# First three inverses by halves, raw weights in two lots, and r loaded by ACT's queue in the first slots

## The chip, the cores and the metric

One NeuronCore of a Trainium2 chip runs the whole program. The metric is the device time of one execution in microseconds (us). A core has five engines that run on their own and wait for each other by semaphores: PE (TensorE, matmuls into PSUM), DVE (VectorE), ACT (ScalarE), POOL (GpSimd) and SP, which here only issues DMAs. ACT issues DMAs too, in its own order of instructions; issues are written SPq and ACTq.

## The reference

Three layers follow each other. The first is a recurrence over 768 steps for 4 batches x 8 heads with a 40x40 state, the second a gated layer on 3072 tokens (320 to 1536 to 320), the third another one (320 to 2048 to 320).

```
for t in range(S):                       # S = 768, batch 4, heads 8, head_dim 40
    y[:, :, t] = einsum('bhd,bhde->bhe', rt, state)
    Sa = einsum('bhde,bhe->bhd', state, at)
    state = state * wt[:, :, None, :] - einsum('bhd,bhe->bhde', Sa, bt) + einsum('bhd,bhe->bhde', vt, kt)
x  = y as (tokens, 320)
x  = (sigmoid(x @ w_gate) * (x @ w_val)) @ w_out          # d_ff 1536
h  = x @ w_in2;  out = (h * sigmoid(1.702 * h)) @ w_out2  # d_ff 2048
```

## The kernel before

**The recurrence in chunks.** The 768 steps are cut into NC = 24 chunks of C = 32 steps; the 4 batches x 32 steps fill the 128 partitions. Within a chunk the recurrence becomes a triangular system of 32x32 for each head and batch. Its inverse is needed as `xt` before `L541` (pe_u) can run. G = 2 chunks share one inversion, so there are 12 inversions, n = 0 to 11, each over 16 (chunk, head) columns: `lc` (ACT, L788) collects the negated matrices, DVE turns them into `ws` (L967, semaphore `turned`), `ws` is solved by substitution, and DVE turns the solution into `xt` (L979, semaphore `xt_out`).

**Substitution.** `substitute` (L173 to L182) takes, for each column j from 1 to 30, one product into a scratch (L179) and one sum into `ws` (L182), each on (31 - j) x j elements per partition. POOL does this. For the first three inversions (`SPLIT = 3`) POOL stops before column `SHARED = 18` and DVE does columns 18 to 30 with `xt`'s other buffer as scratch, inside its own slot (L971 to L977).

**Slots.** All five engines loop over the same SLOTS, c = -8 to 24. Slot c works on chunk c (v, r, state, output) and on the front part of chunk ca = c + 4 (scaling of a and b/k by the decays, transposes, `lkt`). Inversion m is solved by POOL in slots 2m - 2 and 2m - 1 and used first in slot 2m. On PE a slot is, in order: `L515` and `L524` (p, with `lkt` and `state`), `L532` (eight turns of `state`, after `y_out` of the chunk before), `L541` (u), transposes (`L419`), for c < 4 the spread of the inverse decays (`L494`), `L573`, `L585` (pe_lkb), `L616` (pe_wc), `L628` (svu), `L639` (rs) and `L650` (y). `L515`, `L524`, `L541`, `L573`, `L585`, `L628`, `L639` and `L650` are 64 small matmuls each. On DVE: the reciprocal of the decays, `wide_vu` (L923), the sum into `state` (L932), the mask into `lkt` (L941), the decay of `state` (L945), the scans of w (`turn_w`), the split of x into `x_l`, the mask into `svu` (L962), the turns for the inversion, and `y_nat` (L984). Every engine takes its instructions strictly in the written order.

**The spread.** Up to chunk 8 PE spreads `winv` into PSUM banks 4 and 5 or 6 and 7 in turn, and DVE multiplies; from chunk 9 (`BY_PE`) SP's DMAs spread it and POOL multiplies (L361).

**The gated layer inside the slots.** From slot BEGIN = 5 on, three units (here(c, 0), (c, 1), (c, 2)) of the gated layer run in each slot: PE `gate` (L430 to L434), ACT sigmoid (L672), PE `val`, DVE product (L829), ACT `h_hi` (L679), DVE `h_lo` (L835), PE `contract` (L476 to L481). Each of its fp32 matmuls is made of three in fp32r with high and low parts of weights and inputs. For the first 12 units the weights are split on the chip from raw ones (ACT L706, L715, L716; DVE L860, L866, L867), stored to DRAM by SP, and read back later. `load_raw(g)` (L721 to L733) loads the raw weights of two units with seven DMAs on ACT's queue: gate three, value three, output one. It is called at the end of slots 0 and 1 for g = 0 and 1, and after the split of each even unit n = 0, 2, 4, 6 for g = 2 to 5, where it first waits for DVE's splits (`gv_lo`, `wo_lo`).

**The loads.** SP issues w, r, v, a, k and b for each chunk. r (L258 to L263) takes eight DMAs a chunk, into a buffer of two chunks; SP issues r(c + 1) in its pass c between w(c + 7) and v(c + 2).

Of the kernel before, what the change touches and what calls it, by code (L numbers as in the profile page):

```python
# [4 lines left out]
def whole(nc, ctx, ps, r, k, v, w, a, b, w_gate, w_val, w_out, w_in2, w_out2, out, gv_t, wo_t, x2_t, x2_out, stage, x2_stored, moe):  # L5
# [19 lines left out]
    SHARED, SPLIT = 18, 3  # L25
# [51 lines left out]
    ws = sb("ws", [T, 2, C, C])  # L77
# [3 lines left out]
    both = sb("both", [T, 2, 2, C])  # L81
# [6 lines left out]
    EXPAND, ACC = 4, (5, 6, 7)  # L88

# [6 lines left out]
    consts, cleared, steps, late_steps = sem("consts"), sem("cleared"), sem("steps"), sem("late_steps")  # L96
# [8 lines left out]
    s_added, s_done = sem("s_added"), sem("s_done")  # L105
    lc_out, turned, solved, xt_out = sem("lc_out"), sem("turned"), sem("solved"), sem("xt_out")
# [21 lines left out]
    def spread_bank(n):  # L128
        return EXPAND + n % 2 * BP
# [65 lines left out]
    def load_kb(eng, n):  # L195
        upto(eng, pe_y, n - KEPT + 1)
        upto(eng, kb_scaled, n - 2)
        for i in range(B):
            eng.dma_start(by_head(nat_kb[k_rows(i), n % KEPT, i // 2]), steps_of(k, i, n)).then_inc(ld_kb[n % 3], 16)
            eng.dma_start(by_head(nat_kb[b_rows(i), n % KEPT, i // 2]), steps_of(b, i, n)).then_inc(ld_kb[n % 3], 16)  # L200

    @block.sync
    def _(sp):
# [82 lines left out]
        load_r(0)  # L286
# [33 lines left out]
    def _(pool):  # L320
# [42 lines left out]
        for c in SLOTS:  # L363

            n = c // G + 1
            part = c % G
            inverts = 0 <= n < NB
            if inverts:
# [6 lines left out]
                js = list(range(1, SHARED if n < SPLIT else C - 1))[part * PER:(part + 1) * PER]  # L375
                early = n < SPLIT and part == G - 1

            def solve(js):
                substitute(g, ws[:, n % 2], tmp, own, steps, js)

            def done():
                if n < SPLIT:
                    own(2 * SHARED - 1)
                    pool.sem_inc(steps, 2 * (C - 1 - SHARED))
                own(STEPS)
                pool.sem_inc(solved, 1)

            if inverts and early:
                solve(js)
                done()  # L390
            if real(c + LEAD + 1):
                scale_a(c + LEAD + 1)
            if inverts and not early:
# [11 lines left out]
    def _(pe):  # L405
# [80 lines left out]
        def spread_winv(n):  # L486

            if real(n) and n < BY_PE:
                if n == 0:
                    pe.wait_ge(both_made, 1)  # L490
                pe.wait_ge(winv_out, n + 1)
                upto(pe, kb_scaled, n - 1)
                for i in range(BP):
                    ins = mm(ps[:, spread_bank(n) + i, 0:HD], both[half(i)].rearrange("p a b c -> p (a b c)"), winv[half(i), n % 2], start=True, stop=True)  # L494
                ins.then_inc(pe_spread, 1)

        pe.wait_ge(consts, 1)
        pe.wait_ge(cleared, 1)
        for c in SLOTS:
# [76 lines left out]
            if real(ca):  # L576
# [10 lines left out]
                ins.then_inc(pe_lkb, 1)  # L587
            if real(c):
# [20 lines left out]
            if real(ca):  # L609
# [7 lines left out]
                ins.then_inc(pe_wc, 1)  # L617
            val(here(c, 1))
            if real(c):
# [10 lines left out]
                ins.then_inc(pe_svu, 1)  # L630
            gate(here(c, 2))
# [32 lines left out]
    def _(act):  # L664
# [28 lines left out]
        def split(n):  # L693
# [23 lines left out]
            if n >= 0 and n % 2 == 0:  # L717
                load_raw(n // 2 + 2)

        def load_raw(g):  # L720
# [7 lines left out]
            for m, x in enumerate((w_gate, w_val)):  # L728
                dst = raw_tile(g, m)
                act.dma_start(dst[:, 0:2], x[0:2 * T, cols].rearrange("(k p) c -> p k c", p=T)).then_inc(raw_gv[g % 2], 16)  # L730
                for rows in (slice(0, REST), slice(T - REST, T)):
                    act.dma_start(dst[rows, 2], x[2 * T:, cols]).then_inc(raw_gv[g % 2], 16)
            act.dma_start(raw_o[:, g % 2], w_out[cols].rearrange("(f p) c -> p f c", p=T)).then_inc(raw_wo[g % 2], 16)  # L733
# [13 lines left out]
        for c in SLOTS:  # L747
# [50 lines left out]
            if 0 <= c < 2:  # L798
                load_raw(c)
# [11 lines left out]
    def _(dve):  # L811
# [62 lines left out]

        def turn_w(n):
# [22 lines left out]
        for i in range(4):  # L898
            ins = vec.memset(ps[:, i], 0.0)
# [5 lines left out]
        vec.tensor_tensor(both[:], low_rows, high_rows, ALU.add).then_inc(both_made, 1)  # L905
        for c in SLOTS:
# [30 lines left out]
            scale_kb(ca + 1)  # L937
            if real(ca):
# [29 lines left out]
            if c % G == G - 1 and 0 <= c // G + 1 < NB:  # L968
                m = c // G + 1
                dve.wait_ge(solved, m + 1)  # L970
                if m < SPLIT:  # L971
                    def own(n):
                        if n > 2 * SHARED - 1:
                            dve.wait_ge(late_steps, m * 2 * (C - 1 - SHARED) + n - (2 * SHARED - 1))
                    upto(dve, pe_u, m * G)
                    substitute(vec, ws[:, m % 2], xt[:, (m + 1) % 2], own, late_steps, range(SHARED, C - 1))
                    own(2 * (C - 1) - 1)  # L977
# [354 lines left out]
```

## Time and profile before

| | us |
|---|---|
| median of 3 runs (1219.36 to 1223.1) | 1223.01 |
| the profiled execution | 1225.4 |
| its span, from which all rows are read | 1223.3 |

| engine | busy us | share of the span |
|---|---|---|
| PE | 1092.2 | 89% |
| DVE | 602.3 | 49% |
| POOL | 479.7 | 39% |
| ACT | 437.6 | 36% |

```profile
PE   4535667788998999999999999998999999999998
DVE  7586577446754555555543333234344343434343
PEclk8676668888999999999999999999999999999999
DMA  6434213764476666666654454489201010100000
```

Each digit is the busy share of one of 40 equal slices of the span (30.6 us each) in tenths; PEclk is the clock that TensorE was granted, in tenths of full speed. The raw weight transfers took 3.0 to 7.0 us (median 3.9) from issue to landing. "issue" in the rows is time in which an engine waited for nothing that the profile shows. Matmul durations overlap; the distance between two starts is what one costs.

### The profile page before, as it was taken

Reading aid. Unit: us, or ns where it says so; the run is one execution under the profiler, and the core shown is the slowest. Engines: PE = TensorE matmul, PEld = TensorE weight load, DVE = VectorE, ACT = ScalarE, POOL = GpSimd, SP = SyncE. Lnnn points to the kernel's source line nnn. Section 1 sums busy time; section 2 is a strip of 40 time slices with the busy share of each in tenths; the row PEclk is TensorE's granted clock in tenths of the full one; section 3 lists DMA queues with packets and bytes.
Section 4 is the critical chain, followed back from the end, with each engine's and each line's share of the span. In section 5 each row is a group of like instructions: output and inputs, shape, how many; then the busy total and the mean of one; then the engine's idle time right before and its main releaser. Section 6 shows DMA issues by size and latency. Waiting matters only on the chain.

```text
span 1223.3 us, 39704 instructions
## 1 busy us (share of the span) xinstructions
PE 1092.2 (89%) x17196; PEld 906.1 (74%) x17196; DVE 602.3 (49%) x896; ACT 437.6 (36%) x738; POOL 479.7 (39%) x746
## 2 busy tenths in 40 slices
PE   4535667788998999999999999998999999999998
PEld 2434556566777777777777777777899999999997
DVE  7586577446754555555543333234344343434343
ACT  3422324334543344333433222234333333333332
POOL 2763327573565767666775800045201010100000
PEclk8676668888999999999999999999999999999999
DMA  6434213764476666666654454489201010100000
GB/s 99 61 62 96 33 23 85 205 194 142 138 191 176 158 159 172 171 182 161 166 174 133 130 148 143 147 279 321 72 26 48 1 47 0 47 0 21 0 21 21
DMA packets 207006, 136.15 MB, mean 111 GB/s; under 512 B 166017, under 2 KB 184193, under 8 KB 206849
## 3 DMA queue, kind: packets, MB, share of 16 engines
q1 hardware_dynamic: 194592, 126.33, 38.8%
q10 hardware_dynamic: 12256, 7.51, 2.3%
q8 instruction: 126, 2.06, 0.7%
q14 instruction: 32, 0.25, 0.1%
HBM read 107.61 MB, written 21.23 MB: 105 GB/s over the span
## 4 chain that ended last, share of the span: by engine, by line
PE 77%; DVE 8%; issue 4%; ACT 4%; POOL 3%; DMA 2%; ACTq 2%; SPq 1%; DVEq 0%; POOLq 0%
PE ps L430 6%; PE ps L419 6%; PE ps L1195 5%; PE ps L1194 5%; PE ps L1193 5%; PE ps L432 5%; PE ps L431 4%; PE ps L1213 4%; PE ps L1212 4%; PE ps L1214 4%; PE ps L476 2%; PE ps L433 2%; PE ps L434 2%; PE ps L478 2%; PE ps L477 2%
## 5 line engine op out<-in xcount | busy, mean ns | idle before, releaser
L182 POOL TENSOR_TENSOR ws<-ws,tmp 128x84 f32<-128x84 f32 (+10 forms) x321 | 188.0, 586 | 25.1
L179 POOL TENSOR_TENSOR tmp<-ws 128x84 f32<-128x84 f32 (+10 forms) x321 | 179.1, 558 | 22.6
L430 PE MATMUL ps<-x_a,gv 128*128 128x512 f32 x288 | 128.4, 446 | 28.4 <-ACT pair L672 17.0
L1030 POOL CAST x_a<-x_in 128x1536 f32 (+1 forms) x6 | 8.8, 1470 | 321.6 <-PE ps L1216 190.6
L1275 DVE TENSOR_TENSOR g<-pair,ps 128x512 f32<-128x512 f32 x96 | 66.0, 688 | 134.7 <-ACT pair L1254 134.7
L1195 PE MATMUL ps<-wo_hi,gv 128*128 128x320 f32 x384 | 118.7, 309 | 0.0
L1194 PE MATMUL ps<-wo_lo,gv 128*128 128x320 f32 x384 | 118.5, 309 | 0.0
L1193 PE MATMUL ps<-wo_hi,gv 128*128 128x320 f32 x384 | 118.2, 308 | 0.0
L432 PE MATMUL ps<-x_a,gv 128*128 128x512 f32 x288 | 116.2, 404 | 0.0
L431 PE MATMUL ps<-x_l,gv 128*128 128x512 f32 x288 | 115.8, 402 | 0.0
L1254 ACT ACTIVATE pair<-ps 128x512 f32<-128x512 f32 x96 | 57.5, 599 | 147.5 <-PE ps L1216 147.5
L829 DVE TENSOR_TENSOR pair<-pair,ps 128x512 f32<-128x512 f32 x72 | 49.5, 688 | 109.9 <-PE ps L434 95.3
L1263 DVE TENSOR_TENSOR gv<-g,gv 128x512 fp32r<-128x512 f32 x96 | 70.6, 735 | 65.9 <-ACT gv L1242 65.9
L679 ACT CAST h_hi<-pair 128x512 fp32r<-128x512 f32 x72 | 44.7, 621 | 161.4 <-DVE pair L829 161.0
L430 PEld LDWEIGHTS ps<-x_a,gv 128*128 128x128 f32 x288 | 55.7, 193 | 44.5 <-issue 21.4
L835 DVE TENSOR_TENSOR h_lo<-pair,h_hi 128x512 fp32r<-128x512 f32 x72 | 63.0, 876 | 47.5 <-ACT h_hi L679 47.5
L1242 ACT CAST gv<-g 128x512 fp32r<-128x512 f32 x96 | 59.5, 620 | 72.6 <-DVE g L1275 72.6
L672 ACT ACTIVATE pair<-ps 128x512 f32<-128x512 f32 x72 | 43.0, 597 | 113.8 <-PE ps L434 82.4
L1213 PE MATMUL ps<-x_l,wi_hi 128*128 (+1 forms) x192 | 75.8, 395 | 0.0
L1212 PE MATMUL ps<-x_a,wi_hi 128*128 (+1 forms) x192 | 75.6, 394 | 0.0
L1193 PEld LDWEIGHTS ps<-wo_hi,gv 128*128 128x128 f32 x384 | 72.1, 188 | 3.7
L1194 PEld LDWEIGHTS ps<-wo_lo,gv 128*128 128x128 f32 x384 | 72.1, 188 | 3.7
(133 smaller groups left out, 2330.9 us busy)
## 6 DMA issues: line engine op xcount, KB each, us to landing
gv<-gv_t SPq DMA_DIRECT2D x60, 768.0 KB, 6.0
wo<-wo_t SPq DMA_DIRECT2D x60, 320.0 KB, 3.5
gv_t<-gv SPq DMA_DIRECT2D x12, 768.0 KB, 4.2
winv_kb<-winv SPq DMA_DIRECT2D x120, 40.0 KB
nat_w<-w_dram SPq DMA_DIRECT2D x96, 40.0 KB, 2.4
nat_v<-v_dram SPq DMA_DIRECT2D x192, 20.0 KB, 2.0
nat_r<-r_dram SPq DMA_DIRECT2D x192, 20.0 KB, 3.4
wo_t<-wo SPq DMA_DIRECT2D x12, 320.0 KB, 4.6
```

Source lines behind the costliest of these rows:

```text
L179: engine.tensor_tensor(tmp[:, 0:below, 0:j], ws[:, j + 1:C, j:j + 1].to_broadcast([T, below, j]), ws[:, j:j + 1, 0:j].to_broadcast([T, bel ...
L182: engine.tensor_tensor(ws[:, j + 1:C, 0:j], ws[:, j + 1:C, 0:j], tmp[:, 0:below, 0:j], ALU.add).then_inc(step, 1)
L419: ins = turn(ps[0:W2, bank, i * T:(i + 1) * T], cols[:, i * 2 * HW:i * 2 * HW + W2], ident[:])
L430: mm(out, hi[:, cols], x_a[:, at0, m], start=m == 0, stop=False)
L431: mm(out, hi[:, cols], x_l[:, at0, m], start=False, stop=False)
L432: mm(out, lo[:, cols], x_a[:, at0, m], start=False, stop=False)
L1193: mm(acc, g_hi[:, f % HB, rows], wo_hi[:, f], start=(f == 0), stop=False)
L1194: mm(acc, g_hi[:, f % HB, rows], wo_lo[:, f], start=False, stop=False)
L1195: ins = mm(acc, g_lo[:, f % HB, rows], wo_hi[:, f], start=False, stop=(f == NF - 1))
L1212: mm(h, wi_hi[:, k, cols], xa[k], start=(k == 0), stop=False)
L1213: mm(h, wi_hi[:, k, cols], xl[k], start=False, stop=False)
L1263: nc.vector.tensor_tensor(g_lo[:, f % HB], g[:, f % 2], g_hi[:, f % HB].bitcast(F32), ALU.subtract).then_inc(s["lo_done"], 1)
```

## The change

Three things are changed, and PSUM banks are moved to make room for them.

1. **Inversions 0, 1 and 2 by halves.** The 32x32 triangle is cut in two 16x16 triangles and a lower-left 16x16 corner. POOL clears the corner in `ws`, and solves both triangles at once (`substitute_halves`, j = 1 to 14, two instructions each, 2 x (15 - j) x j elements), all in the first of the two slots. DVE turns the result twice (`turn_halves`): into `xt[m]`, and with a strided read into the other `xt` buffer. PE multiplies `lkt` by the second (`half1`, 64 small matmuls, PSUM bank 6), DVE masks and copies that into `corner`, PE multiplies again (`half2`, 64 small matmuls, bank 7), and DVE adds it into `xt` (`join`), which then posts `xt_out`. This happens in slots -1, 1 and 3. DVE no longer does columns 18 to 30. `scale_a` now comes before POOL's wait for `turned` in these slots, and after the first columns in later ones. The spread of the decays uses banks 4 and 5 alone, and DVE's start clears one more bank and makes `later`.
2. **Raw weights in two lots.** `load_raw(g, m)`: m = 0 is gate (three DMAs) after the even unit, m = 1 is value and output (four DMAs) after the odd one; g = 0 and 1 are spread over slots 0 to 3.
3. **r on ACT's queue** in slots 0 to 4: `load_r(act, c + 1)`, right after the copy of `wc` and ahead of `lc`. From slot 5 on SP issues it as before.

```
+    def substitute_halves(engine, n, tmp, own, step):
+        at0 = n % 2 * C * C
+        d = ws_all[:, at0:at0 + 2 * (HC * C + HC)].rearrange("p (x y) -> p x y", x=2)[:, :, 0:HC * C].rearrange("p x (t s) -> p x t s", s=C)
+        for j in range(1, HC - 1):
+            below = HC - 1 - j
+            size = [T, 2, below, j]
...
+            own(2 * j - 1)
+            engine.tensor_tensor(part, d[:, :, j + 1:HC, j:j + 1].to_broadcast(size), d[:, :, j:j + 1, 0:j].to_broadcast(size), ALU.mult).then_inc(step, 1)
+            own(2 * j)
+            engine.tensor_tensor(d[:, :, j + 1:HC, 0:j], d[:, :, j + 1:HC, 0:j], part, ALU.add).then_inc(step, 1)
+    def halved(c):
+        m = c // G + 1
+        return m if c % G == G - 1 and 0 <= m < HALVES else None
# POOL
+            if first_ones:
+                scale_a(c + LEAD + 1)
                 if part == 0:
                     pool.wait_ge(turned, n + 1)
+                    if first_ones:
+                        g.memset(ws[:, n % 2, HC:, 0:HC], 0.0)
...
+            if first_ones and part == 0:
+                substitute_halves(g, n, tmp, own, steps)
+                own(2 * (HC - 1) - 1)
+                pool.sem_inc(steps, 2 * (C - HC))
+                done()
# PE
-                upto(pe, kb_scaled, n - 1)
+                upto(pe, kb_scaled, n)
+        def half1(m):
+            pe.wait_ge(half_turned, m + 1)
+            for q in range(G * H):
+                n, h = m * G + q // H, q % H
+                for i in range(B):
+                    ins = mm(ps[b_rows(i), HALF1, q * HC:(q + 1) * HC], lkt[b_rows(i), n % LEAD, h % Z, i // 2 * J + h // Z],
+                             xt[b_rows(i), (m + 1) % 2, 0:HC, q], start=True, stop=True)
+            ins.then_inc(pe_half1, 1)
+        def half2(m):
+            pe.wait_ge(corner_out, m + 1)
+            for q in range(G * H):
+                for i in range(B):
+                    upper = slice(b_rows(i).start, b_rows(i).start + HC)
+                    ins = mm(ps[upper, HALF2, q * HC:(q + 1) * HC], corner[b_rows(i), q], xt[b_rows(i), m % 2, HC:, q], start=True, stop=True)
+            ins.then_inc(pe_half2, 1)
...
+            if c < 0:                      # after pe_lkb; for c >= 0 after pe_wc
+                half1(halved(c))
...
+            if c >= 0:                     # after pe_svu; for c < 0 after pe_wc
+                half2(halved(c))
# ACT
-            if n >= 0 and n % 2 == 0:
-                load_raw(n // 2 + 2)
+            if n >= 0:
+                load_raw(n // 2 + 2, n % 2)
...
                 copy(wc[:, ca % WCN], ps[0:W2, Y1, 3 * T:3 * T + B * J].rearrange("p (j i) -> p i j", j=J)).then_inc(wc_out, 1)
+            if 0 <= c < BEGIN:
+                load_r(act, c + 1)
             result(late(here(c, 1)))
...
-            if 0 <= c < 2:
-                load_raw(c)
+            if 0 <= c < 4:
+                load_raw(c // 2, c % 2)
# DVE
+        def turn_halves(m):                # c < 0: after scale_kb; c >= 0: after the decay of state
+                dve.wait_ge(solved, m + 1)
+                upto(dve, pe_u, m * G)
+                vec.transpose(flat(xt[:, m % 2]), flat(ws[:, m % 2]))
+                vec.transpose(xt[:, (m + 1) % 2], ws[:, m % 2].rearrange("p t s -> p s t")).then_inc(half_turned, 1)
+        def corners(m):                    # c < 0: after the decay; c >= 0: ahead of svu
+                dve.wait_ge(pe_half1, m + 1)
+                vec.tensor_tensor(corner, ps[:, HALF1, 0:G * H * HC].rearrange("p (q s) -> p q s", s=HC),
+                                  later[:].unsqueeze(2).to_broadcast([T, G * H, HC]), ALU.mult).then_inc(corner_out, 1)
+        def join(m):                       # c < 0: after corners; c >= 0: after svu
+                dve.wait_ge(pe_half2, m + 1)
+                x = xt[:, m % 2, HC:, 0:G * H].rearrange("p t q -> p q t")
+                vec.tensor_tensor(x, x, ps[:, HALF2, 0:G * H * HC].rearrange("p (q t) -> p q t", t=HC), ALU.add).then_inc(xt_out, 1)
...
-                if m < SPLIT:
-                    upto(dve, pe_u, m * G)
-                    substitute(vec, ws[:, m % 2], xt[:, (m + 1) % 2], own, late_steps, range(SHARED, C - 1))
```

## Rows read from the trace of the kernel before

**Rows 1.** Stretches: length; PE, PEld, DVE, ACT, POOL busy (count); clock; DMA share, GB/s.
```profile
97.14:129.73 32.59, 16.15 (x568) 13.11 (x569) 26.23 (x44) 7.98 (x13) 17.04 (x32) 0.66 0.45 84
150.68:180.04 29.36, 17.43 (x568) 13.96 (x569) 22.66 (x44) 8.07 (x13) 6.99 (x16) 0.62 0.13 20
202.82:245.05 42.23, 32.20 (x628) 24.96 (x628) 22.59 (x36) 14.98 (x31) 27.17 (x47) 0.87 0.65 189
245.05:282.60 37.55, 32.02 (x636) 25.28 (x637) 20.07 (x34) 15.61 (x31) 23.66 (x32) 0.88 0.55 157
282.60:318.45 35.85, 32.42 (x636) 25.26 (x636) 23.84 (x35) 15.12 (x31) 17.15 (x33) 0.90 0.57 163
411.57:440.88 29.31, 29.16 (x636) 23.23 (x636) 17.71 (x23) 11.72 (x19) 20.26 (x38) 1.00 0.67 169
```

**Rows 2.** Waits of PE, 76 to 182 us: total us, times, longest.
```profile
PE ps L532 <- DVE y_nat L988: 19.5, 2, 10.8
PE ps L541 <- DVE xt L979: 16.3, 1, 16.3
```

**Rows 3.** Groups of DVE, 60.37 to 76.1 us: busy, mean ns, idle before.
```profile
L182 DVE TENSOR_TENSOR ws<-ws,xt 128x234 f32<-128x234 f32 (+12 forms) x13 | 7.2, 553 | 0.4
L179 DVE TENSOR_TENSOR xt<-ws 128x234 f32<-128x234 f32 (+12 forms) x13 | 6.4, 493 | 0.4
...
L979 DVE STREAM_TRANSPOSE xt<-ws 128x1024 f32<-128x1024 f32 x1 | 1.2, 1246 | 0.0
```

**Rows 4.** Timeline of POOL, inversion 0: start, duration (us), instruction.
```profile
37.12 0.25 POOL L179 TENSOR_TENSOR tmp<-ws 128x30 f32<-128x30 f32 x1
...
40.10 0.37 POOL L179 TENSOR_TENSOR tmp<-ws 128x108 f32<-128x108 f32 x1
...
41.04 0.45 POOL L179 TENSOR_TENSOR tmp<-ws 128x130 f32<-128x130 f32 x1
```

**Rows 5.** Timeline of DVE (slots -1, 1) and PE (slot 0); in brackets idle before.
```profile
54.79 0.69 DVE L941 TENSOR_TENSOR lkt<-ps,mask 128x512 f32<-128x512 f32 x1 [3.99 <-PE ps L585]
...
104.05 0.81 DVE L945 TENSOR_TENSOR state<-state,wc 104x640 f32<-104x640 f32 x1
...
76.26 1.30 PE L541 MATMUL ps<-p_nat,xt 32*32 32x40 f32 x64 [16.30 <-DVE xt L979]
```

**Rows 6.** Timeline of PE in slots 0 to 2, stops marked issue.
```profile
92.11 0.89 PE L515 MATMUL ps<-nat_v,lkt 32*32 32x40 f32 x41 [2.86 <-issue]
...
96.03 1.07 PE L541 MATMUL ps<-p_nat,xt 32*32 32x40 f32 x49 [0.18 <-issue]
...
115.32 0.72 PE L524 MATMUL ps<-state,at 40*32 40x40 f32 x38 [3.00 <-issue]
```

**Rows 7.** The page's DMA queues: packets, MB, share of 16 engines.
```profile
q8 instruction: 126, 2.06, 0.7%
```

**Rows 8.** Timeline of SP's DMA issues: r.
```profile
36.42 4.25 SPq L263 DMA_DIRECT2D nat_r<-r_dram  x8
...
138.86 5.93 SPq L263 DMA_DIRECT2D nat_r<-r_dram  x8
```

**Rows 9.** Timelines of ACT and of PE in slot 4.
```profile
187.99 2.66 ACT L788 ACTIVATE lc<-lkt 32x256 f32<-32x256 f32 x4
...
194.07 1.29 PE L650 MATMUL ps<-nat_kb,svu 64*32 64x40 f32 x64 [2.29 <-DVE svu L962]
```

**Rows 10.** Timeline of ACT and its issues in slot 5, unit 0.
```profile
211.53 0.40 ACTq L730 DMA_DIRECT2D stage<-moe_w_gate_dram  x1
...
216.79 0.60 ACT L672 ACTIVATE pair<-ps 128x512 f32<-128x512 f32 x1 [7.90 <-issue]
```

**Rows 11.** Waits of PE, 202 to 320 us.
```profile
PE ps L430 <- ACT pair L672: 12.5, 3, 5.4
PE ps L541 <- ACT p_nat L752: 4.7, 1, 4.7
```

**Rows 12.** Table by stretch, behind the first sigmoid that came late.
```profile
218.00:227.00 9.00, 9.00 (x96) 6.53 (x98) 5.64 (x11) 5.92 (x14) 5.83 (x14) 0.50 0.56 155
```

More of the change, by code:

```diff
@@ L76, in whole @@
     lc = sb("lc", [T, C, C])
-    ws = sb("ws", [T, 2, C, C])
+    ws_all = sb("ws", [T, 2 * C * C + C])
+    ws = ws_all[:, 0:2 * C * C].rearrange("p (n t s) -> p n t s", n=2, s=C)
+    corner = moe["pair"][:, 1, 0:G * H * HC].rearrange("p (q s) -> p q s", s=HC)
+    later = sb("later", [T, 1])
     tmp = sb("tmp", [T, C, C])
@@ L95, in whole @@
     spread = [sem(f"spread{i}") for i in range(2)]
-    consts, cleared, steps, late_steps = sem("consts"), sem("cleared"), sem("steps"), sem("late_steps")
+    consts, cleared, steps, later_made = sem("consts"), sem("cleared"), sem("steps"), sem("later_made")
     w_turned, scanned, wex_out, winc_out, winv_out = (sem(n) for n in ("w_turned", "scanned", "wex_out", "winc_out", "winv_out"))
@@ L200, in load_kb, with load_r @@
             eng.dma_start(by_head(nat_kb[b_rows(i), n % KEPT, i // 2]), steps_of(b, i, n)).then_inc(ld_kb[n % 3], 16)
+    def load_r(eng, n):
+        if real(n):
+            upto(eng, pe_rt, n - 1)
+            for i in range(B):
+                for y in range(Y):
+                    eng.dma_start(nat_r[quarter(i), n % 2, y::2, 0:D], steps_of(r, i, n)[:, y * Q:(y + 1) * Q]).then_inc(ld_r[n % 2], 16)
     @block.sync
@@ L285, in _ @@
         load_v(0)
-        load_r(0)
+        load_r(sp, 0)
         load_w(5)
@@ L367, in _ @@
             inverts = 0 <= n < NB
+            first_ones = inverts and n < HALVES
+            if first_ones:
+                scale_a(c + LEAD + 1)
             if inverts:
@@ L373, in _ @@
                     pool.wait_ge(turned, n + 1)
+                    if first_ones:
+                        g.memset(ws[:, n % 2, HC:, 0:HC], 0.0)
                     g.memset(flat(ws[:, n % 2])[:, 0:C * C:C + 1], 1.0).then_inc(steps, 1)
-                js = list(range(1, SHARED if n < SPLIT else C - 1))[part * PER:(part + 1) * PER]
-                early = n < SPLIT and part == G - 1
+                js = list(range(1, C - 1))[part * PER:(part + 1) * PER]
             def solve(js):
@@ L381, in done @@
             def done():
-                if n < SPLIT:
-                    own(2 * SHARED - 1)
-                    pool.sem_inc(steps, 2 * (C - 1 - SHARED))
                 own(STEPS)
                 pool.sem_inc(solved, 1)
[L388 to L393, printed above, removed]
+            if inverts and not first_ones:
                 solve(js[0:PER // 2])
             if real(c + LEAD + 1):
+                if not first_ones:
+                    scale_a(c + LEAD + 1)
                 scale_kb(c + LEAD + 1)
-            if inverts and not early:
+            if inverts and not first_ones:
                 solve(js[PER // 2:])
@@ L617, in _ @@
                 ins.then_inc(pe_wc, 1)
+            if c >= 0:
+                half1(halved(c))
+            else:
+                half2(halved(c))
             val(here(c, 1))
@@ L630, in _ @@
                 ins.then_inc(pe_svu, 1)
+            if c >= 0:
+                half2(halved(c))
             gate(here(c, 2))
@@ L727, in load_raw @@
             cols = slice(2 * g * T, 2 * (g + 1) * T)
[L728 to L733, printed above, removed]
+            x, dst = (w_gate, w_val)[m], raw_tile(g, m)
+            act.dma_start(dst[:, 0:2], x[0:2 * T, cols].rearrange("(k p) c -> p k c", p=T)).then_inc(raw_gv[g % 2], 16)
+            for rows in (slice(0, REST), slice(T - REST, T)):
+                act.dma_start(dst[rows, 2], x[2 * T:, cols]).then_inc(raw_gv[g % 2], 16)
+            if m == 1:
+                act.dma_start(raw_o[:, g % 2], w_out[cols].rearrange("(f p) c -> p f c", p=T)).then_inc(raw_wo[g % 2], 16)
         def widen(n):
@@ L897, in _ @@
         vec.memset(first[:, :, 0:1], 1.0)
-        for i in range(4):
+        vec.memset(later[:], 1.0).then_inc(later_made, 1)
+        for i in (0, 1, 2, 3, HALF2):
             ins = vec.memset(ps[:, i], 0.0)
@@ L904, in _ @@
                                for i in range(2))
-        vec.tensor_tensor(both[:], low_rows, high_rows, ALU.add).then_inc(both_made, 1)
+        vec.tensor_tensor(both, low_rows, high_rows, ALU.add).then_inc(both_made, 1)
+        dve.wait_ge(later_made, 1)
+        vec.tensor_tensor(later[:], mask[:, HC:HC + 1], later[:], ALU.subtract).then_inc(later_made, 1)
         for c in SLOTS:
```

47 lines of the change are left out of this document (31 added, 16 removed).

## The prediction

> **What bounds the kernel now.** I read the granted clock and the busy lines of the page first (PE 89% busy, full clock from about 360 us on), then a table by stretch. I call "slot c" the pass of the loop over c, cut where the vector engine starts `wide_vu` of chunk c. A late slot of the gated layer takes 29.31 us at full clock with PE busy 29.16 of it [rows 1]: from there on only PE matters, and nothing in this diff touches it. The room is earlier, in two places.
>
> Place one, slots 0 to 4, ahead of the gated layer. The waits of PE there are 16.3 us for `xt` (the first inverse), and 19.5 us in two pieces for `y_nat`, which the vector engine could not make because it stood in the late steps of inverses 1 and 2 [rows 2]. Those late steps are 13 products and 13 sums on DVE, 6.4 + 7.2 us, and a turn of 1.2 us [rows 3]. Slots 1 and 3, which carry them, last 32.59 and 29.36 us with PE busy about half of it [rows 1].
>
> Place two, slots 5 to 7: 42.23, 37.55 and 35.85 us against 29.31 for the same work, 27.7 us too much [rows 1]. Four times there ACT issues seven DMAs for raw weights before it may run the next sigmoid: the first starts at 211.53, the sigmoid at 216.79, after 7.90 us in which ACT did nothing [rows 10]. PE stood 12.5 us for such sigmoids and 4.7 us for the `p_nat` behind one [rows 11]. After the first of them PE ran 9 us at clock 0.50, the 1.2 GHz level [rows 12].
>
> **First inverse (slot -1).** POOL: 28 instructions in place of 34, each on 28 to 112 elements. Three pairs of 30, 58 and 84 elements took 2.98 us (37.12 to 40.10), the pair of 108 took 0.94 [rows 4]. Fourteen pairs at 0.9 to 0.95 make 12.5 to 13.3 us; I take 12.8. POOL starts at about 37.2 (the `scale_a` between is moved ahead, a memset added, the DVE start-up is some 0.7 us longer through one more bank cleared and two small operations, and no DVE idle covers that), so it is done at about 50. DVE comes to the new turns at 50.80 + 0.7 (54.79 less the 3.99 it idled there) [rows 5]: no wait. The two turns, 1.25 each by the row of `xt` [rows 3], fit in that 3.99 us hole. The second reads with a stride that no row here shows; at twice the price it still fits.
>
> PE was ready for `xt` at 76.26 - 16.30 = 59.96 [rows 5]. Added ahead of it: the first 64 small matmuls (1.30 us, as the 64 of `L541` [rows 5]), 0.9 of them beside the DVE mask work, so 0.4; 0.5 for the corner on DVE; the second 64, 1.3; 0.7 start-up; about 1.0 of instruction supply (next). So `xt` is used at about 63.9: **-12.3 us**. Bounds: -9 if POOL needs three us more than its slack and supply is bad, -14 if supply costs nothing.
>
> **Supply of PE's instructions.** In dense stretches of small matmuls PE stops with no wait: 41 matmuls from 92.11, then 64, 8 and 15 more, and a new stop before 96.03: 128 matmuls in 3.92 us; elsewhere the stop is 3.00 us [rows 6]. The instruction queue moved 2.06 MB in 126 packets [rows 7], 16.3 KB each, for 17196 matmuls, that is some 136 matmuls each. I read this as one packet per 128 matmuls, at best every 3.9 us. The change adds 128 matmuls, one packet, to each of slots -1, 1 and 3, in the densest part. The Trainium skill (Runtime: NRT & Kernel Launch, Instruction fetch mechanics) says the fetch is hidden, because the sequencer dispatches more slowly than blocks are filled in; by that slots 1 and 3 would each be about 4 us shorter than I make them and slot -1 about 1. The stops in the rows speak against it.
>
> **Slots 1 and 3.** In slot 1 the decay of `state` on DVE ends at 104.05 + 0.81 = 104.86 [rows 5]. Then two turns, 2.5: 107.4. From there PE has 448 small matmuls to the end of `L524` (half1, svu, half2, rs, y, and two of the next slot): 3.5 packets at 3.92 = 13.7, less about 1.2 for what is already in: 119.9. The eight state turns at half clock and the 64 of `L541` add 3.1: 123.0. The slot is 25.9 long instead of 32.59, and a raw lot beside it costs some 0.7: **-6.0**. The DVE side is not later: ACT's `lc` ends some 4.5 us later through the r loads, at about 113.5, the turn into `ws` at 115, and pe_y is not ready before 116. What DVE no longer does is 13.6 us of steps; what is late next is PE's supply. Slot 3 by the same steps: 26.2 instead of 29.36, **-3.1**. Bounds for each: 5.0 us a packet (the 3.00 stop behind 38 + 64 + 26 matmuls) takes 4 off the gain; no supply cost adds 4. Slots 0 and 2 carry no inverse: -0.5 (a smaller raw burst in slot 0) and 0.
>
> **r on ACT's queue (slots 0 to 4).** Eight issues took 4.25 us on SP, 5.93 in a busy stretch [rows 8]. SP is freed of them, and nothing waits for SP there. On ACT they stand behind `wc`, and queued behind them are `lc`, `widen`, the weight splits and `p_nat`. In slots 0 to 3 that is covered: `p_nat` comes about 8 us after `wc`, and `lc` is not due before pe_y. r itself is due 12 us or more after its issue ends. In slot 4 there is no cover: `lc` starts at 187.99 and takes 2.66, the first split follows it at once, DVE's `gv` and then `svu` follow that, and PE's `L650` already stood 2.29 us for `svu` [rows 9]. So the whole issue time lands on the path: **+4.3** (0 if ACT works off its queue meanwhile, 5.9 at the dear row). The Trainium skill (DMA: Bandwidth & Descriptors, Issuing engines are not separate DMA queues) says the issue time that another queue saves is usually small beside the transfer. By that this move would be worth nothing and cost nothing, and the sum 4.3 less; the issue times of the rows are not small.
>
> **Raw weights in two lots.** Per event ACT issues three DMAs (gate) at the even unit and four (value, output) at the odd one. The seven took 216.79 - 211.53 = 5.26 [rows 10]; four sevenths are 3.0, and with the large output DMA among them 3.3. The wait for DVE's splits ahead of the issues stays. Four events at 3.3: -13.2 of the 17.2 us that PE stood [rows 11]; about 1 us per event stays. The rest of the 27.7 us, 10.5, is mostly PE at 1.2 GHz after each stop (means 0.87, 0.88, 0.90 in the three slots [rows 1]). PE stood 3 to 5 us before each drop; with 1 us I expect no drop: -10.0, bounds 0 and -10.5. The odd lot: ACT issues 3.3 us ahead of sigmoid(n+1). Where PE asks for that sigmoid late (units 3 and 5) it is hidden; in units 1 and 7 I take 0.5 each. POOL's inverse 3 ended 2 us before DVE asked for it; slot 5 is shorter by about 8 up to there but starts 4.3 later: 0.5. Together **-21.7** (-9 to -24).
>
> **Sum.** -12.3 - 0.5 - 6.0 - 3.1 + 4.3 - 21.7 = -39.3. From slot 8 on all shifts as one. The profiled execution took 1225.4 (span 1223.3), so 1186; the median of the runs shown is 1223.0, 2.4 lower. I state 1184, between the two bases.
>
> **Rivals.**
> (a) Supply and the POOL steps eat more: 5.0 us a packet, and 4-level access patterns that slow POOL's short operations. For: the 3.00 stop, and nothing shows such patterns. Against: quiet slots gave 3.9. +9: 1193. Chance 0.16.
> (b) The clock still drops after each shortened stop: +10: 1194. For: slots 1 and 3 have means of 0.66 and 0.62 [rows 1], in part beside stops of 1 to 3 us. Against: the dense gated stretch. 0.12.
> (c) The page's rule, supply is hidden: -9: 1175. 0.08. With free r issues too: 1171.
> (d) Slower than before: the second lot comes too late. It is issued at the odd unit and wanted at the next even one, a third of 29.31, 9.8 us, on; less 3.3 of issue it must land within 6.5. Each us over that is paid four times, and behind it stand splits, sigmoid and PE. It eats the whole gain from a landing of about 16 us on; at 18 the time is 1184 + 4 x 11.5 = 1230. For: the transfers meet the kept weights' stores in the same slots. Against: the raw transfers landed after 3.0 to 7.0 us (table of the profile). 0.03.
> (e) The change doesn't shorten the chain in the first slots (the halves wait for each other on three engines as long as the old steps took): +20: 1204. 0.06.
> My case: 0.53, own range 1176 to 1192. No difference: 0.02.
>
> **Numbers.** The range reaches over (a), (b) and (c): 1170 to 1200. A change under 0.3% could not be told from none; every case but (d) and a sliver is far beyond it: faster 0.95, same 0.02, slower 0.03.
>
> **What would show it.** Right: `xt` used first near 64 us; slots 1 and 3 near 26 us, with stops marked issue every 128 matmuls between half1 and `L524`; in slot 4 `lc` 4 us behind `wc`; in slots 5 to 7 ACT's issue stops near 4.5 us, PE's waits for the sigmoid under 1.5 each, and clock over 0.95. Wrong: ACT idle for raw weights, DVE idle for `solved`, or clock 0.5 in the gated slots.

## The result and the profile after

The changed kernel takes 1201.42 us (median of 4 runs, 1198.66 to 1205.1) against 1222.8 before: a ratio of 0.9842, interval 0.9809 to 0.9874. It gained 21.4 us where 39 were forecast, and lies 1.4 us above the range. The profiled execution took 1201.06 (before 1225.4), 24.3 less.

The page of the changed kernel: span, busy time by engine, the slices of PE and its granted clock, and the queue that brings instructions (packets, MB, share).

```profile
span 1199.4 us, 41164 instructions
PE 1096.5 (91%) x17964; PEld 912.1 (76%) x17964; DVE 572.6 (48%) x830; ACT 436.8 (36%) x738; POOL 449.6 (37%) x731
...
PE   3566876998999999999999999889999999999998
...
PEclk8566768999989999999999999999999999999999
...
q8 instruction: 132, 2.16, 0.8%
```

The slices of PE first reach 9 at the eighth, where they did at the eleventh before. And the PE line holds the first surprise: 17964 matmuls instead of 17196, so 768 more. The change adds six small products (two halves of three inversions) of 64 matmuls, 384 in the code. Each is two records.

The table by stretch of the changed kernel, slots 0, 1, 3, 4, 5, 6, 7 and 9, cut as before (columns of [rows 1]):

```profile
70.27:92.87 22.60, 15.61 (x565) 13.01 (x566) 9.59 (x15) 7.56 (x12) 6.50 (x18) 0.73 0.42 72
92.87:122.64 29.77, 19.88 (x824) 16.55 (x825) 15.24 (x21) 7.97 (x13) 8.21 (x23) 0.67 0.33 60
143.00:172.34 29.34, 21.07 (x824) 17.70 (x825) 15.46 (x22) 7.97 (x13) 6.64 (x16) 0.62 0.23 46
172.34:198.30 25.96, 16.40 (x572) 14.04 (x573) 14.97 (x22) 12.12 (x21) 18.48 (x26) 0.77 0.38 81
198.30:228.32 30.02, 27.57 (x628) 21.75 (x628) 23.02 (x36) 14.97 (x31) 21.77 (x40) 1.00 0.59 166
228.32:259.76 31.44, 29.69 (x640) 23.61 (x640) 21.74 (x33) 15.38 (x31) 17.84 (x24) 1.00 0.67 200
259.76:293.39 33.63, 30.34 (x634) 23.82 (x633) 23.75 (x37) 15.21 (x31) 21.12 (x41) 0.95 0.64 178
323.22:359.62 36.40, 32.39 (x636) 25.65 (x636) 17.32 (x26) 12.85 (x21) 22.48 (x43) 0.91 0.72 177
```

Slots 1 and 3 have 824 matmuls where [rows 1] had 568: 256 more, not 128. DVE's busy time there fell as planned, from 26.23 and 22.66 to 15.24 and 15.46. Slot 3 is no shorter (29.36 before). Slots 5 to 7 have the full clock in two of three and are 20.5 us shorter together (95.1 against 115.6).

Place by place, in us; a negative number is time saved:

| | forecast | measured | miss |
|---|---|---|---|
| start of slot 0 (78.07 before, 70.27 after) | -12.3 | -7.8 | 4.5 |
| slot 0 (19.1, 22.6) | -0.5 | +3.5 | 4.0 |
| slot 1 (32.6, 29.8) | -6.0 | -2.8 | 3.2 |
| slot 2 (21.0, 20.4) | 0 | -0.6 | -0.6 |
| slot 3 (29.4, 29.3) | -3.1 | 0.0 | 3.1 |
| slot 4 (22.8, 26.0) | +4.3 | +3.2 | -1.1 |
| slots 5 to 7 | -21.7 | -20.5 | 1.2 |
| slot 8 | 0 | +0.3 | 0.3 |
| slot 9 (34.3, 36.4) | 0 | +2.1 | 2.1 |
| all after it | 0 | -1.3 | -1.3 |

Nearly all of the miss is made before slot 4. The timeline of PE in the changed kernel's slot 1 (start, duration, engine, line, operation, count, then the idle time before it and what ended it) shows how:

```profile
102.98 1.27 PE L533 MATMUL ps<-xt,lkt 32*32 32x16 f32 x128 [2.28 <-DVE xt L942]
104.19 0.65 PE L685 MATMUL ps<-rt,vut 40*64 40x32 f32 x27
106.78 1.28 PE L685 MATMUL ps<-rt,vut 40*64 40x32 f32 x37 [1.94 <-issue]
107.99 0.94 PE L545 MATMUL ps<-xt,pair 32*16 32x16 f32 x91
111.34 0.50 PE L545 MATMUL ps<-xt,pair 32*16 32x16 f32 x37 [2.40 <-issue]
...
115.29 0.88 PE L709 MATMUL ps<-nat_kb,svu 64*32 64x40 f32 x38 [1.53 <-issue]
...
119.06 0.73 PE L575 MATMUL ps<-state,at 40*32 40x40 f32 x39 [1.25 <-issue]
```

`half1` (L533) is 128 records, `half2` (L545) is 91 + 37 = 128. And the stops marked issue come where they were expected: from 106.78 it is 37 + 91 = 128 records to the stop before 111.34, 4.56 us on; the next two follow after 127 each (the rows left out hold the others), at 115.29 (3.95) and 119.06 (3.77). The mechanism is the one of the forecast. The number of packets is not: two for each inversion instead of one. The page agrees: the instruction queue moved 132 packets where it had moved 126 [rows 7], six more for three inversions.

The Trainium skill (Runtime: NRT & Kernel Launch, Instruction fetch mechanics) has the fetch hidden behind the sequencer's own pace. These stops of 1.25 to 2.40 us in PE's sequence, at equal counts of matmuls, don't agree with that; nor does the second experiment.

ACT in the changed kernel's slots 4 and 5 (same columns; ACTq are its DMA issues):

```profile
180.03 4.11 ACTq L231 DMA_DIRECT2D nat_r<-r_dram  x7
184.24 2.57 ACT L849 ACTIVATE lc<-lkt 32x256 f32<-32x256 f32 x4 [4.07 <-issue]
...
205.54 0.43 ACTq L788 DMA_DIRECT2D stage<-moe_w_gate_dram  x1
206.00 1.16 ACTq L790 DMA_DIRECT2D stage<-moe_w_gate_dram  x2
207.27 0.60 ACT L731 ACTIVATE pair<-ps 128x512 f32<-128x512 f32 x1 [2.89 <-issue]
...
226.16 0.60 ACT L731 ACTIVATE pair<-ps 128x512 f32<-128x512 f32 x1 [4.02 <-issue]
```

In slot 4 `lc` waits 4.07 us behind the r loads, as forecast. In slot 5 the sigmoid (L731) starts 2.89 us after ACT's last work, where it was 7.90 [rows 10]; behind the larger lot it is 4.02. PE's waits between 172 and 360 us (total, times, longest) hold what is left of the old 12.5 and 4.7 us [rows 11]:

```profile
PE ps L709 <- DVE svu L1058: 8.5, 4, 6.7
PE ps L458 <- DVE pair L890: 4.9, 5, 2.5
PE ps L458 <- DMA gv<-gv_t: 2.1, 1, 2.1
PE ps L592 <- ACT p_nat L811: 1.3, 1, 1.3
PE ps L458 <- ACT pair L731: 1.3, 2, 1.0
```

The sigmoid keeps PE 1.3 us in two pieces. The 6.7 us for `svu` are slot 4: the r loads held `lc`, that held the split of the weights on ACT, that DVE's `gv`, and that `svu`.

### The profile page after: what moved, and what is told of

Same layout as the page of the kernel before. It is cut to its first block, busy times and chain, and to the rows that moved or that the text cites. A ratio compares the mean times of both kernels' runs of the same rounds, so it can differ in the third digit from the quotient of the medians.

```text
span 1199.4 us, 41164 instructions
## 1 busy us (share of the span) xinstructions
PE 1096.5 (91%) x17964; PEld 912.1 (76%) x17964; DVE 572.6 (48%) x830; ACT 436.8 (36%) x738; POOL 449.6 (37%) x731
## 4 chain that ended last, share of the span: by engine, by line
PE 74%; SPq 11%; issue 5%; DVE 5%; ACT 2%; POOL 1%; DMA 1%; ACTq 0%; DVEq 0%; POOLq 0%
PE ps L458 5%; PE ps L447 5%; PE ps L1286 5%; PE ps L1285 5%; PE ps L1284 5%; PE ps L460 4%; PE ps L459 4%; PE ps L1304 4%; PE ps L1303 4%; PE ps L1305 4%; SPq L287 2%; PE ps L504 2%; PE ps L506 2%; PE ps L505 2%; SPq L231 2%
## 5 line engine op out<-in xcount | busy, mean ns | idle before, releaser
L187 POOL TENSOR_TENSOR ws<-ws,tmp 128x30 f32<-128x30 f32 (+5 forms) x270 | 158.0, 585 | 21.2
L184 POOL TENSOR_TENSOR tmp<-ws 128x30 f32<-128x30 f32 (+5 forms) x270 | 148.2, 549 | 20.0
L458 PE MATMUL ps<-x_a,gv 128*128 128x512 f32 x288 | 125.3, 435 | 18.6 <-DVE pair L890 11.4
L460 PE MATMUL ps<-x_a,gv 128*128 128x512 f32 x288 | 113.7, 395 | 0.0
L459 PE MATMUL ps<-x_l,gv 128*128 128x512 f32 x288 | 113.3, 394 | 0.0
L890 DVE TENSOR_TENSOR pair<-pair,ps 128x512 f32<-128x512 f32 x72 | 49.5, 688 | 96.1 <-PE ps L462 87.6
L896 DVE TENSOR_TENSOR h_lo<-pair,h_hi 128x512 fp32r<-128x512 f32 x72 | 63.9, 888 | 48.2 <-ACT h_hi L738 48.2
L731 ACT ACTIVATE pair<-ps 128x512 f32<-128x512 f32 x72 | 43.0, 597 | 100.2 <-PE ps L462 81.1
```

What stands on the lines that cost most here:

```text
L184: engine.tensor_tensor(tmp[:, 0:below, 0:j], ws[:, j + 1:C, j:j + 1].to_broadcast([T, below, j]), ws[:, j:j + 1, 0:j].to_broadcast([T, bel ...
L187: engine.tensor_tensor(ws[:, j + 1:C, 0:j], ws[:, j + 1:C, 0:j], tmp[:, 0:below, 0:j], ALU.add).then_inc(step, 1)
L458: mm(out, hi[:, cols], x_a[:, at0, m], start=m == 0, stop=False)
L459: mm(out, hi[:, cols], x_l[:, at0, m], start=False, stop=False)
L460: mm(out, lo[:, cols], x_a[:, at0, m], start=False, stop=False)
```

## The experiments

The time of the kernel before differs by some us from chip to chip (medians of 1217.7 to 1223.3), so each ratio is taken against runs of it on the same chip. A difference of ratios is turned into us with 1222.

### One inversion by halves

```
-    HALVES, HC = 3, C // 2
+    HALVES, HC = 1, C // 2
```

POOL then solves inversions 1 and 2 in full, over two slots, and DVE helps it no more. That takes 512 records, four packets, out of slots 1 and 3.

> The changed kernel, but only inversion 0 goes by halves (HALVES = 1); POOL solves inversions 1 and 2 alone by all 30 columns, as it does later ones. DVE's late steps stay gone. Theory (supply): each fp32 matmul is two records, so the halves add 256 records, two packets of about 128, to each of slots -1, 1 and 3, and each packet costs at least 3.9 us in the dense part; without them slots 1 and 3 fall from 29.8 and 29.3 to about 21 to 22, near slot 2 (20.4): 1201 - 15 = 1186 us. POOL has 35 us of work and more than 40 us for each. Rival (POOL is then the bound): DVE waits for POOL's solution at the end of slots 1 and 3, and the slots stay at 27 or more: 1197 to 1205.

Measured: 1188.74 us, ratio 0.9734 (0.9685 to 0.9783), 13 us less than the changed kernel. Its table by stretch, slots 0, 1, 3 and 9:

```profile
68.92:92.48 23.56, 16.14 (x565) 13.21 (x566) 10.15 (x15) 7.58 (x12) 21.21 (x33) 0.72 0.46 74
92.48:115.31 22.83, 17.66 (x568) 14.32 (x569) 12.40 (x18) 8.01 (x13) 13.33 (x32) 0.65 0.41 75
135.68:156.97 21.29, 15.71 (x568) 12.68 (x569) 12.84 (x19) 7.94 (x13) 16.37 (x36) 0.74 0.29 60
304.02:341.91 37.89, 30.78 (x636) 24.36 (x636) 17.97 (x26) 12.82 (x21) 21.84 (x43) 0.95 0.76 180
```

Slots 1 and 3 last 22.8 and 21.3 us instead of 29.8 and 29.3: 15.0 us for four packets (with the hand-overs of the halves between the engines, which go too). Halves for inversions 1 and 2 were a loss beside this: what pays in slots 1 and 3 is to take the late steps off DVE, and POOL alone finishes these inversions in time (DVE's turns into `xt` at 110.52 and 152.16 wait for nothing).

### More matmuls in the first half product

Hand-overs and supply both went in the last run. Here only the matmuls grow, by one packet for each of the three inversions, and no wait is added. `half1` computes the same values twice:

```
-            for q in range(G * H):
+            for q in [*range(G * H), *range(G * H)]:
```

> The changed kernel with the first 64 matmuls of each half product done twice (same values, same bank): 128 records, one packet, more in slots -1, 1 and 3. Theory (supply): one more packet each at 3 to 4 us: +9 to +12 us, 1210 to 1213, with stops marked issue one more per slot. Rival (what costs is the hand-over between DVE and PE, not the number of matmuls): only the 1.3 us that 64 small matmuls take, +2 to +4, 1203 to 1205.

Measured: 1214.02 us, ratio 0.9918 (0.9882 to 0.9953), so 9.3 us more than the changed kernel by the ratios and 12.6 by the medians. Slots 1 and 3 in the table by stretch:

```profile
95.08:128.88 33.80, 22.01 (x952) 18.62 (x953) 15.25 (x21) 7.93 (x13) 8.44 (x23) 0.65 0.30 55
151.64:185.23 33.59, 23.02 (x952) 19.55 (x953) 15.23 (x21) 7.92 (x13) 6.63 (x16) 0.60 0.15 34
```

128 more records make slot 1 longer by 4.0 and slot 3 by 4.3 us, though PE is busy for only 2.1 and 2.0 us more. The 128 records of `half1` themselves lasted 1.27 in the changed kernel. In slot 1 PE stopped for issue five times (before 108.58, 113.29, 117.30, 121.26 and 125.31 us) where it had stopped four times. The price of a packet in these slots is shown by itself, and waiting between the engines is not what makes it. Slot -1 ended 2.5 us later and slot 2, which has no half, was 2.4 longer too; the cause of the latter is open.

### The parts alone

Three kernels with one part of the change each. The first has inversions by halves alone: `load_raw` as before, and

```
-            if c >= BEGIN:
-                load_r(sp, c + 1)
+            load_r(sp, c + 1)
```

> The kernel before with the halves alone; raw weights in one lot, r on SP. Theory: the halves shorten slots -1 to 3 by 4 to 8 us net and nothing later: 1215 to 1219. Rival (by the prediction's own steps): 21.9 us: 1201.

Measured: 1214.31 us, ratio 0.9943 (0.9912 to 0.9975), -7.0. Slots 1 and 3 are 31.7 and 28.8. In the profiled execution slot 5 starts 4.7 us earlier than before, and later slots gain too, against the theory: slots 5 to 9 are 42.1, 36.0, 33.8, 29.3 and 30.6, where they were 42.2, 37.6, 35.9, 29.5 and 34.3. Why slots 6, 7 and 9 are shorter is open.

The second has the raw weights in two lots alone, in the kernel before:

```
-            if n >= 0 and n % 2 == 0:
-                load_raw(n // 2 + 2)
+            if n >= 0:
+                load_raw(n // 2 + 2, n % 2)
```

> The kernel before with the raw weights in two lots alone. Theory: slots 5 to 7 lose what they lost in the changed kernel, 20.5 us, and nothing else moves: 1202 to 1203, so that this part alone is worth the whole change. Rival (the lots need the halves or r on ACT's queue to pay): above 1210.

Measured: 1211.71 us, ratio 0.9924 (0.9894 to 0.9954), -9.3, a miss by some 9 us: the median lies above 1210, where the rival had put it. Slots 5 to 7 of its profiled execution, which took 1207.0:

```profile
201.38:233.31 31.93, 28.23 (x628) 21.77 (x628) 22.93 (x36) 15.00 (x31) 21.49 (x36) 1.00 0.70 189
233.31:264.46 31.15, 29.36 (x636) 23.23 (x636) 19.97 (x33) 15.42 (x31) 18.36 (x31) 1.00 0.75 210
264.46:296.31 31.85, 29.60 (x636) 23.34 (x636) 23.16 (x35) 15.23 (x31) 22.03 (x37) 1.00 0.65 186
```

In that execution the part did what it should: 94.9 us against 115.6, -20.7. Part of it is given back in slot 9, which takes 37.2 instead of 34.3. The ten runs lie in two groups, four at 1206 to 1208 and six at 1210 to 1215, and the profile is of the lower one; what parts them is open, since one profile shows one execution only. So -20.7 is what the part did in one of the better executions, and the rival is not ruled out.

The third has r on ACT's queue alone, in the kernel before:

```
-            load_r(c + 1)
+            if c >= BEGIN:
+                load_r(sp, c + 1)
...
+            if 0 <= c < BEGIN:
+                load_r(act, c + 1)
```

> The kernel before with r on ACT's queue in slots 0 to 4 alone. Theory: slot 4 grows by the issue time of eight DMAs, 22.8 to 27, slots 0 to 3 change by less than 1 us each, and 1 to 2 us come back in slot 5 at most: 1223 to 1226. Rival (SP's queue held slots 0 to 3 up, and r off it shortens them): those slots fall by 2 us each and the time to 1218.

Measured: 1234.45 us, ratio 1.0087 (1.0056 to 1.0118), +10.6. Both theories missed: they put the cost in slot 4 alone, or expected a gain. Slots 1 and 4 in its table by stretch:

```profile
101.10:137.27 36.17, 16.29 (x568) 13.24 (x569) 26.23 (x44) 7.93 (x13) 17.04 (x32) 0.64 0.30 61
192.14:217.73 25.59, 16.17 (x572) 13.87 (x573) 14.56 (x21) 12.15 (x21) 17.29 (x24) 0.79 0.40 85
```

Slot 4 pays 2.8 us, and slots 0, 1 and 3 pay 4.0, 3.6 and 3.5. The timeline of its DVE in slot 1 names the wait:

```profile
116.58 1.25 DVE L970 STREAM_TRANSPOSE ws<-lc 128x1024 f32<-128x1024 f32 x1 [4.52 <-ACT lc L791]
```

The turn for the next inversion waits 4.52 us for `lc` (0.60 before), and in this kernel the late steps and `y_nat` follow it on DVE; PE waits 14.5 us for `y_nat` in this slot instead of 10.8. Slot 0 has no late steps. What grew there are PE's stops for issue, 6.1 us instead of 3.0, right after a stand of 16.27 us:

```profile
76.19 1.29 PE L542 MATMUL ps<-p_nat,xt 32*32 32x40 f32 x64 [16.27 <-DVE xt L982]
```

```profile
PE ps L516 <- issue: 2.5, 1, 2.5
PE ps L640 <- issue: 2.3, 1, 2.3
PE ps L542 <- issue: 1.3, 1, 1.3
```

The reason is open; the DMA engines were busier in that slot (a share of 0.48 against 0.37). Slots 5 to 7 give back 5.2 us. The first two parts alone sum to -16.3; with -19 for the whole change there is no cost of 10.6 left. With the late steps gone, the late `lc` of slots 1 and 3 has nothing behind it that PE waits for.

### r on ACT's queue in slots 0 to 3 only, with one inversion by halves

```
-            if c >= BEGIN:
+            if c >= BEGIN - 1:
                 load_r(sp, c + 1)
...
-            if 0 <= c < BEGIN:
+            if 0 <= c < BEGIN - 1:
                 load_r(act, c + 1)
```

> Inversion 0 alone by halves, and r on ACT's queue in slots 0 to 3 only; SP issues r(5) in slot 4. Theory: slot 4 falls from 26.5 to about 22.2 us (21.6 to 21.8 where SP issues r), the rest stays: 1188.7 - 4.3, 1184 to 1185 us. Rival (slot 4 is long for another reason, the shorter slots before it): slot 4 stays at 26 and the time at 1188.

Measured: 1185.78 us, ratio 0.9692 (0.9655 to 0.9728), 3.0 less than with r in slot 4 too by the medians, 5.1 by the ratios. Slot 4 went from 26.5 to 22.5: 3.9 us for this one load, near the +4.3 of the forecast.

### No inversion by halves

```
-    HALVES, HC = 3, C // 2
+    HALVES, HC = 0, C // 2
```

> The changed kernel with no inversion by halves (HALVES = 0): POOL solves all twelve alone, the raw lots and r on ACT's queue as changed. Theory (supply): the first inverse is about 8 us later (POOL 37 us for 30 columns: wide_vu of chunk 0 at 77 to 79 instead of 69), but PE enters slot 0 with its instructions fetched, so slot 0 takes 19 to 20 instead of 23.6: 4 to 6 us slower than e1, 1193 to 1195. Rival (slot 0 is long for another reason): slot 0 stays at 23, and the time is 1197 or more.

Measured: 1194.33 us, ratio 0.9782 (0.9734 to 0.9829). So the first inversion by halves is worth 5.6 us by the medians (5.9 by the ratios, whose intervals overlap a little), though slot 0 starts 10.5 us earlier with it (68.92 against 79.43). The rest is lost in slot 0 itself: it lasts 23.6 with it and 18.5 without. PE's waits in slot 0, first without any inversion by halves:

```profile
PE ps L566 <- issue: 1.1, 1, 1.1
```

and with the first one by halves:

```profile
PE ps L566 <- issue: 3.0, 1, 3.0
PE ps L698 <- issue: 2.3, 1, 2.3
...
PE ps L592 <- issue: 0.4, 1, 0.4
```

With one more stop of 0.3, 6.0 us of issue stops against 1.1: that is nearly the whole difference of 5.0. The timeline of PE without halves shows what came before:

```profile
77.62 1.29 PE L592 MATMUL ps<-p_nat,xt 32*32 32x40 f32 x64 [15.79 <-DVE xt L1070]
```

By the theory PE's next instructions were brought in while it stood 15.79 us for the first inverse, and without the stand the supply is late in the slot that follows. The time fits, but the other runs don't bear this out as the cause: after stands of 16.3 us slot 0 had 2.5 us of stops with the lots alone, 3.0 in the kernel before, and 6.1 with r on ACT's queue alone, as much as here without a stand. The first halves also put 256 more records ahead of slot 0; 128 more still, in the second experiment, left it at 22.3 us. What sets the stops of slot 0 stays open.

### More of POOL's steps ahead of its DMA wait

Slot 9 takes 38.0 us in the kernel with r on ACT's queue in slots 0 to 3. The timeline of DVE in slot 9 of the first experiment, which has the same slot 9 (37.9), says why:

```profile
331.29 1.25 DVE L1070 STREAM_TRANSPOSE xt<-ws 128x1024 f32<-128x1024 f32 x1 [5.88 <-POOLq L412]
```

DVE waits 5.88 us for POOL's `solved` of inversion 5. POOL itself had waited, in the changed kernel, in slots 8 and 9, for the spread decays that it needs for `scale_kb` (timeline of POOL in slot 8; in slot 9 the wait was 9.52 us):

```profile
305.79 1.56 POOL L386 TENSOR_TENSOR nat_kb<-nat_kb,winv_kb 128x640 f32<-128x640 f32 x1 [10.88 <-DMA winv_kb<-winv]
```

It could do more columns in that time. To the kernel with r on ACT in slots 0 to 3:

```
+            before_kb = 11
             if inverts and not first_ones:
-                solve(js[0:PER // 2])
+                solve(js[0:before_kb])
...
-                solve(js[PER // 2:])
+                solve(js[before_kb:])
```

> e5 with POOL doing 11 columns instead of 7 ahead of scale_a and scale_kb. Theory: slot 9 takes 37.9 us because POOL's inversion 5 comes 5.9 us late, after 20 us of waits for winv_kb in slots 8 and 9; with more columns ahead of the wait those shrink, and slot 9 falls to 31 to 33: 1179 to 1181 us. Rival (then a and kb come late for PE): slots from 5 on grow by 1 us or more each, 1190 or more.

Measured: 1180.9 us, ratio 0.9667 (0.9632 to 0.9702), 4.9 us less by the medians and 3.1 by the ratios. Slot 9 in its table by stretch, 38.0 to 32.3 us and at full clock:

```profile
302.36:334.67 32.31, 29.53 (x636) 23.34 (x636) 18.50 (x25) 12.94 (x21) 17.59 (x37) 1.00 0.69 180
```

The same turn of DVE now waits 1.31 us.

### r back on SP's queue

Twice: in the kernel just told, and in the changed kernel. Both have `load_r(sp, c + 1)` in every slot and no `load_r(act, ...)`.

> e8 with all of r on SP's queue. Theory: r on ACT's queue is worth 1 to 2 us in each of slots 0 to 2 once DVE's late steps are gone (slots 0 to 2 were 23.8, 31.7, 22.0 with the halves and r on SP, 22.6, 29.8, 20.4 in the changed kernel): 1184 to 1186 against 1180.9. Rival (ACT's issues cost there what they save on SP): within 2 us of e8, 1179 to 1183.

Measured: 1174.56 us, ratio 0.9653 (0.9615 to 0.9691) against 0.9667: the same within the intervals, as the rival had it; the theory, 3 to 5 us more, missed. It is the fastest kernel of the study, 3.5% under the kernel before and 2% under the changed one, by the ratios. In the profiled executions slots 0, 1 and 3 are 1.8, 2.7 and 2.0 us shorter than with r on ACT's queue and slot 8 is 2.1 longer; the lower median stands beside a lower one of the kernel before on that chip (1217.7 against 1223.3), and the ratios differ by less than their intervals. Its slot 1 lasts 19.5 us.

> The changed kernel with all of r on SP's queue; halves and lots as changed. Theory: slot 4 gives back 4.2 us (26.0 to 21.8), slots 0 to 3 lose 1 to 2 each: net 0 to 2, 1199 to 1203. Rival (by the run with r on ACT's queue alone, 10 us slower than the kernel before): r on ACT costs in every slot, and 6 us or more come back: 1195 or less.

Measured: 1199.62 us, ratio 0.9852 (0.9815 to 0.989) against 0.9842: no difference. Slot 4 is back at 21.9 (26.0), slots 1 and 2 are 0.7 and 1.3 longer, slots 0 and 3 are 0.4 and 0.6 shorter, slots 5 to 7 together 1.1 shorter, and the profiled executions differ by 2.2 us in all. Beside the other two parts, r on ACT's queue is worth nothing that can be measured.

## Why the prediction was right and where it failed

**The step that failed: the size of the supply term.** The forecast said that the change "adds 128 matmuls, one packet, to each of slots -1, 1 and 3", and counted 448 small matmuls from `half1` to the end of `L524`. It counted `half1` and `half2` as 64 each, from the code, and set them beside records, of which `L541` has 64. But `L541` has 64 records because each of its 32 fp32 matmuls is two. (The 64 that stand in the description of the kernel for `L515` to `L650` are such records, and those for `half1` and `half2` are calls in the code.) The half products are 128 records each, two packets for an inversion. That is one packet too few, some 4 us, in each of slots -1, 1 and 3. The misses there are 4.5, 3.2 and 3.1; in slot -1 the stops account for 3.4 (next), so the count stands behind some 9.7 of the 15.0 by which the profiled execution missed. A row could have told: matmuls of before by line, divided by the calls that the loop makes.

**Slot -1 (-12.3, measured -7.8).** POOL was right: fourteen pairs took 12.7 us, from 38.56 to 51.27, for a forecast of 12.8. The strided turn took 1.92 us, the other 1.23, and both fit in. Supply was put at 1.0: PE stopped 0.64 us within `half1`, 1.74 within `half2` and 2.00 within `L575`, and `xt` was used at 68.91 instead of 63.9. Those stops make 3.4 of the 5.0. The start made 1.1: PE came to `L636` at 54.62, 1.8 us later than to `L585` before (52.79), where 0.7 was forecast. Up to 1.3 of the 1.8 can be chance, since the kernel with the lots alone, whose start is that of before, used `xt` at 77.55 instead of 76.26. The other 0.5 I can't place.

**Slot 0 (-0.5, measured +3.5).** Not foreseen. In the changed kernel the issue stops of slot 0 are 5.6 us against 3.0 before, which is 2.6 of the 3.5. The pair of runs with and without the first halves shows 4.9 us more of them with the halves. That the stand of 16 us had been the time in which PE's instructions came in is argued and not shown: the run with r on ACT's queue alone had that stand and 6.1 us of stops.

**Slots 1 and 3 (-6.0 and -3.1, measured -2.8 and 0.0).** What DVE loses and where PE is bound was right (`half1` started 10.1 us into slot 1, for a forecast of 10.3); the failed count is enough for the size. It follows too that the plan was not the best use of these slots: one packet more than forecast eats the gain of slot 3, and POOL alone does better.

**Slot 4 (+4.3, measured +3.2).** Right, chain and all: `lc` 4.07 us late, then the splits, `gv`, `svu`. The forecast that slots 0 to 3 cover the same issue was right for this kernel. In the kernel before, r on ACT's queue cost 10.6 us: in slots 1 and 3 the late steps stood behind `lc`, and slot 0 had longer stops. The cover was one part of the change doing another a service.

**Raw weights in two lots (-21.7, measured -20.5).** Right in place and, in the profiled execution, in size: issue stops of 2.89 and 4.02, PE's waits for the sigmoid 1.3 us in all, clock 1.00, 1.00 and 0.95. The 10.0 that I gave to the clock came as 9.0 (PE's busy time in the three slots fell from 96.6 to 87.6). Not all of it need be the lots' own: with the halves alone slots 6 and 7 were 1.5 and 2.1 shorter, and over ten runs the lots alone were worth 9.3 us.

**Slot 9 (0, measured +2.1).** Not foreseen, and more with fewer halves (37.9): the forecast let everything from slot 8 on shift as one. POOL's late inversion 5 is part of this slot, but it was late before the change too: DVE waited 4.67 us for it then, 2.96 in the changed kernel, 5.88 with one inversion by halves and 7.41 with the lots alone. In the changed kernel it is PE's busy time that grew, from 30.6 to 32.4 us (clock 0.95 and 0.91), and 2.1 us of its waits were for weights read back from DRAM (`gv`). How these hang together is open.

**The rivals.** The time lies nearest to (e), 1204, but not by its mechanism: in slot 1 PE waited 2.28 us for the turned half and stopped 7.1 us for issue, and adding matmuls moved the time without any change of hand-overs. (a) named the right resource, with a dearer packet (5.0 us; in slots -1, 1 and 3 it was 3.6 to 4.6, in slot 0 once 5.0) and slow patterns on POOL (there were none); what was dear was the number of packets. (b), (c) and (d) fell with the clock, the stops and the short waits above. The range was too narrow on the side of the supply: it held the price of a packet open and took the count as known.

## What to carry to other kernels

Count an added matmul in the trace's records, by dividing the records of a similar line by its calls, before any price per record is used. Where PE stops for "issue" in short matmuls as in these slots, each 128 records cost some 4 us, so an algorithm that trades another engine's work for small matmuls there has to save more than that. A wait taken away doesn't shorten the time by its length: slot 0 started 10.5 us earlier with the first halves and lasted 5.0 longer. When one part of a change takes work from an engine, price the other parts on the changed kernel, since a part that costs time alone (+10.6 us for r on ACT's queue) may cost nothing beside the others.

## What the runs showed of the hardware

- fp32 matmuls make two records each: 384 more in the code made 768 more on the page, and two packets for each inversion on the instruction queue (126 to 132).
- PE stopped every 127 or 128 records in stretches of small matmuls, with 3.6 to 4.6 us from stop to stop in slots -1, 1 and 3 of the changed kernel and 5.0 in its slot 0. 128 more matmul records in slots 1 and 3 made them 4.0 and 4.3 us longer, with 2 us more of busy time.
- In the slot after a stand of 15.8 to 16.3 us such stops summed to 1.1, 2.5, 3.0 and 6.1 us in four kernels; without the stand it was 6.0.
- The transpose on DVE of 128x1024 took 1.23 us read in order and 1.92 with the strided read.
- POOL's four-level patterns cost nothing extra that shows: 28 short instructions took 12.7 us, where plain ones by [rows 4] would make 12.5 to 13.3.
